# Up and down projections on TensorE in another order: two pairs of up blocks back to back, down parts in turns, no loop

### What is the reference?

```python
# attention-like stage: x is (4, 4096, 192), weight_gen is (4, 4096, 8 heads, 7 taps)
w = exp(weight_gen - max(weight_gen, -1)); w = w / (sum(w, -1) + 1e-9)
# each token: sum over its 7 latest tokens, weighted by head (24 columns of x each)
x = einsum('bshk,bskhg->bshg', w, x_unf).reshape(16384, 192)
# gated feed-forward stage: w_gate, w_val are (192, 1536), w_out is (1536, 192)
g = x @ w_gate
out = (g * (1 / (1 + exp(-g))) * (x @ w_val)) @ w_out
```

### Which lines change?

The group loop on TensorE is written out for all groups (`n` and the counts it waits for are constants). The table of runs is a new one: no runs behind the up blocks of slots 5 and 10, two runs in slots 6 and 11, the transposes between the two runs of slot 8. Inside a run, all entries work on the first pair of PSUM banks before any works on the second. The `Exp` of the later softmax chunks moves from slot 2 to slot 0 of its group. The four output tiles are placed so that a pair lies in adjacent banks, and the last group is copied, added and stored in two halves.

```diff
-RUNS_IN_SLOT = [(((-4, 1), (-3, 0)), ((-3, 1), (-2, 0))), (((-2, 1), (-1, 0)), ((-1, 1),)), (), (((0, 0),),)] + [
-    (((k, 1), (k + 1, 0)),) for k in range(8)]
+RUNS_IN_SLOT = [
+    (((-4, 1), (-3, 0)), ((-3, 1), (-2, 0))),
+    (((-2, 1), (-1, 0)), ((-1, 1),)),
+    (),
+    (((0, 0),),),
+    (((0, 1), (1, 0)),),
+    (),
+    (((1, 1), (2, 0)), ((2, 1), (3, 0))),
+    (((3, 1), (4, 0)),),
+    (((4, 1), (5, 0)), ((5, 1),)),
+    (((6, 0),),),
+    (),
+    (((6, 1), (7, 0)), ((7, 1), (8, 0))),
+]
-MAX_AT, SUB_AT, EXP_AT, SUM_AT, NORM_AT = (0, 9), (0, 10), (1, 2), (1, 7), (2, 3)
+MAX_AT, SUB_AT, EXP_AT, SUM_AT, NORM_AT = (0, 9), (0, 10), (1, 0), (1, 7), (2, 3)
...
+        def place(t):
+            return 2 * (t % 2) + t // 2
...
             def down(run):
                 for n, j, half, first in run:
                     down_waits(n, j, half, first)
-                    opens = (j, half) == (0, 0)
-                    for i in range(2):
+                for i in range(2):
+                    if any(half == 1 for _, _, half, _ in run):
+                        pe.wait_ge(bank_left, GT * (taken["runs"] - 1) + 2 * (i + 1))
+                        if i == 1 and taken["ended"]:
+                            pe.wait_ge(down_done, taken["ended"])
+                    for at, (n, j, half, first) in enumerate(run):
+                        opens = (j, half) == (0, 0)
                         for low in (False, True) if opens else (True, False):
-                            down_pass(n, j, half, i, low, enters=low != opens, leaves=low == opens)
+                            down_pass(n, j, half, i, low, enters=low != opens, leaves=low == opens,
+                                      leaves_bank=at == len(run) - 1)
...
-                if j == XT_SLOT and not final:
-                    pe.wait_ge(conv_steps, (n + 2) * NC)
-                    pe.wait_ge(hid_done, q)
                 both(up_hi[:, 2, :], tail_lo[par], stop=True)
...
-                    if j == XT_SLOT and not final:
-                        transposes(n + 1, 1 - par)
-                    for run in RUNS_IN_SLOT[j]:
+                    for at, run in enumerate(RUNS_IN_SLOT[j]):
+                        if (j, at) == (XT_SLOT, 1) and not final:
+                            pe.wait_ge(conv_steps, (n + 2) * NC)
+                            pe.wait_ge(hid_done, slot(n, j))
+                            transposes(n + 1, 1 - par)
...
-            with nc.Fori(0, (NG - 2) // PE_BODY, engines=[pe.engine], hint_back_edge=True) as it:
-                for i in range(1, PE_BODY + 1):
-                    group(PE_BODY * it + i, i % 2)
+            for n in range(1, NG - 1):
+                group(n, n % 2)
...
+            def copy_last():
+                act.wait_ge(out_copied, NG - 1)
+                for h in range(2):
+                    act.wait_ge(*((tiles_done, 1) if h == 0 else (down_done, slot(NG - 1, MT))))
+                    nc.scalar.copy(out_half[:].rearrange("p (h l d) -> p h l d", h=2, l=2)[:, h],
+                                   down_pairs[:, h, :, D:2 * D]).then_inc(half_copied, 1)
```

More of the change, by code:

```diff
@@ L106 @@
 DIFF_BANKS = (4, 5, 6, 7, 0, 1)
-PE_BODY = 6
 HALF = P // 2
@@ L171, in build @@
         down_ps = ps[:, 4 * 512:8 * 512].rearrange("p (b c) -> p b c", b=GT)
+        down_pairs = ps[:, 4 * 512:8 * 512].rearrange("p (h l c) -> p h l c", h=2, l=2)
         taps_loaded = [sem(f"taps_loaded{i}") for i in range(3)]
@@ L201, in build @@
         down_done = sem("down_done")
+        tiles_done = sem("tiles_done")
         bank_left = sem("bank_left")
@@ L267, in softmax_tiles, with bank, tiles_at @@
             return w, st, spread
-        def bank(par, j):
-            return (par + j + (j > XT_SLOT)) % 2
+        def bank(par, j, final=False):
+            return (par + j + (j > XT_SLOT and not final)) % 2
+        def place(t):
+            return 2 * (t % 2) + t // 2
+        def tiles_at(tile):
+            return tile[:].rearrange("p (l h d) -> p h l d", l=2, h=2)
         def xt_bank(g, par):
@@ L358, in _ @@
             load_last(NG - 1, 1)
-            for g in range(NG - 4, NG):
+            for g in range(NG - 4, NG - 1):
                 store(g, g % 2, FIRST_GROUP if g + FIRST_GROUP < NG else FIRST_GROUP - NG)
+            last = out_own[:, (FIRST_GROUP - 1) * GX:FIRST_GROUP * GX].rearrange("p (l h d) -> p h l d", l=2, h=2)
+            for h in range(2):
+                sp.wait_ge(out_copied, NG + h)
+                sp.dma_start(last[:, h], tiles_at(out_sb[1])[:, h]).then_inc(out_free[1], 16)
             for i in range(2):
-                sp.wait_ge(out_free[i], 16 + 16 * NG // 2)
+                sp.wait_ge(out_free[i], 16 + 16 * NG // 2 + 16 * i)
         @block.gpsimd
@@ L409, in up @@
                         pe.wait_ge(weights_lo, c)
-                q, b = slot(n, j), bank(par, j)
-                if j == XT_SLOT + 1:
+                q, b = slot(n, j), bank(par, j, final)
+                if j == XT_SLOT + 1 and not final:
                     pe.wait_ge(hid_done, q)
@@ L465, in down_waits, with down_pass @@
                     pe.wait_ge(lo_done, slot(n, j) + 1)
-            def down_pass(n, j, half, i, low, enters, leaves):
+            taken = {"runs": 0, "ended": 0}
+            def down_pass(n, j, half, i, low, enters, leaves, leaves_bank):
                 p = (i + 2 * half + 2 * (j % 2)) % GT
                 part, width = (hid_lo[j % RING], D) if low else (hid_hi[j % RING], 2 * D)
-                if enters and half == 1:
-                    pe.wait_ge(bank_left, GT * slot(n, j) + 2 * (i + 1))
                 for rows, t in ((LOWER, p), (UPPER, (p + 2) % GT)):
-                    last = nc.tensor.matmul(down_ps[:, t, 0:width], part[rows, t * P:(t + 1) * P],
+                    last = nc.tensor.matmul(down_ps[:, place(t), 0:width], part[rows, t * P:(t + 1) * P],
                                             down_w[rows, j, 0:width], start=enters and (j, half) == (0, 0),
                                             stop=leaves and (j, half) == (MT - 1, 1))
[L480 to L483, removed]
+                    closes = leaves and half == 1
+                    if closes and i == 1 and rows == UPPER:
+                        last.then_inc(down_done, 1)
+                    elif closes and (n, j) == (NG - 1, MT - 1) and rows == UPPER:
+                        last.then_inc(tiles_done, 1)
+                    elif leaves and leaves_bank:
+                        last.then_inc(bank_left, 2 if closes and i == 1 else 1)
             def down(run):
@@ L488, in down @@
                     down_waits(n, j, half, first)
-                    opens = (j, half) == (0, 0)
-                    for i in range(2):
-                        for low in (False, True) if opens else (True, False):
-                            down_pass(n, j, half, i, low, enters=low != opens, leaves=low == opens)
+                for i in range(2):
[5 more added lines that the diff above has]
+                        opens = (j, half) == (0, 0)
+                        for low in (False, True) if opens else (True, False):
+                            down_pass(n, j, half, i, low, enters=low != opens, leaves=low == opens,
+                                      leaves_bank=at == len(run) - 1)
+                taken["runs"] += 1
+                n, j, half, _ = run[-1]
+                taken["ended"] = half * (slot(n, j) + 1)
             def group(n, par, first=False, final=False):
@@ L609, in group @@
                         act.wait_ge(hid_done, q - 1)
-                    nc.scalar.activation(silu[j % 2][:], gate_ps[bank(par, j)], ACT.Silu).then_inc(silu_done, 1)
+                    nc.scalar.activation(silu[j % 2][:], gate_ps[bank(par, j, final)], ACT.Silu).then_inc(silu_done, 1)
                     if chunk is not None and (turn, j) == EXP_AT:
@@ L639, in _ @@
             hid_high(NG - 1, MT - 1, guarded=True)
-            copy_half(NG - 1)
+            copy_last()
         @block.vector
@@ L723, in add_out, with add_last @@
                 dve.wait_ge(out_free[par], 16 * (stores + 1))
-                nc.vector.tensor_tensor(out_sb[par][:].rearrange("p (t d) -> p t d", t=GT),
-                                        down_ps[:, :, 0:D], out_half[:].rearrange("p (t d) -> p t d", t=GT),
+                nc.vector.tensor_tensor(tiles_at(out_sb[par]), down_pairs[:, :, :, 0:D],
+                                        out_half[:].rearrange("p (h l d) -> p h l d", h=2, l=2),
                                         ALU.add).then_inc(out_copied, 1)
+            def add_last(par, stores):
+                dve.wait_ge(out_free[par], 16 * (stores + 1))
+                for h in range(2):
+                    dve.wait_ge(half_copied, NG + h)
+                    nc.vector.tensor_tensor(tiles_at(out_sb[par])[:, h], down_pairs[:, h, :, 0:D],
+                                            out_half[:].rearrange("p (h l d) -> p h l d", h=2, l=2)[:, h],
```

(5 more changed lines are left out.)

### Where does the old version spend its time?

The page is one execution under the profiler, slowest core; times in us unless marked ns, Lnnn a source line. Parts: engine busy times, 40 slices in busy tenths (PEclk is TensorE's granted clock), DMA queues, the critical chain, the costliest instruction groups (busy, mean ns, idle before and its releaser), DMA issues.

```text
span 1296.5 us, 33445 instructions
## 1 busy us (share of the span) xinstructions
PE 1269.7 (98%) x13467; PEld 1108.8 (86%) x13467; DVE 976.4 (75%) x1403; ACT 642.9 (50%) x1133; POOL 6.6 (1%) x14
## 2 busy tenths in 40 slices
PE   5999999999999999999999999999999999999998
PEld 3888888888888888888888888888888888888887
DVE  7977777777787777777788777887787777777743
ACT  6454555534644446545355454555454455544452
POOL 0000000000000000000000000000000000100000
PEclk9999999999999999999999999999999999999999
DMA  9111010111001110101110011101011100110000
GB/s 304 41 44 44 15 43 32 44 44 45 14 32 44 43 45 14 44 32 44 45 43 14 32 45 44 44 18 40 32 44 44 45 14 32 44 44 13 14 14 13
DMA packets 13562, 53.46 MB, mean 41 GB/s; under 512 B 1376, under 2 KB 4704, under 8 KB 13280
## 3 DMA queue, kind: packets, MB, share of 16 engines
q1 hardware_dynamic: 13408, 51.25, 11.5%
HBM read 38.66 MB, written 12.58 MB: 40 GB/s over the span
## 4 chain that ended last, share of the span: by engine, by line
PE 93%; DVE 1%; issue 1%; ACT 0%; DVEq 0%
PE ps L423 57%; PE ps L477 32%; PE ps L424 3%; DVE hid L765 1%; PE ps L394 1%; ACT silu L610 0%; DVE stat L739 0%; DVE out_sb L724 0%; ACT out_half L600 0%; DVE hid_lo L717 0%; DVE attn_main L697 0%; DVE stat L743 0%; DVE attn_tail L698 0%; DVE stat L741 0%; DVEq L764 0%
## 5 line engine op out<-in xcount | busy, mean ns | idle before, releaser
L610 ACT ACTIVATE silu<-ps 128x512 f32<-128x512 f32 x384 | 229.8, 599 | 608.3 <-PE ps L423 608.2
L765 DVE TENSOR_TENSOR hid<-ps,silu 128x512 f32<-128x512 f32 x384 | 264.7, 689 | 295.8 <-PE ps L424 216.0
L477 PE MATMUL ps<-down_w,hid_hi 64*128 64x384 f32 x3072 | 469.1, 356 | 0.0
L477 PE MATMUL ps<-down_w,hid_lo 64*128 64x192 f32 x3072 | 393.5, 252 | 0.0
L477 PEld LDWEIGHTS ps<-down_w,hid_lo 64*128 64x128 f32 x3072 | 293.4, 187 | 16.1
L477 PEld LDWEIGHTS ps<-down_w,hid_hi 64*128 64x128 f32 x3072 | 289.7, 184 | 12.2
L717 DVE TENSOR_TENSOR hid_lo<-hid,hid_hi 128x512 fp32r<-128x512 f32 x384 | 262.0, 682 | 0.1
L593 ACT CAST hid_hi<-hid 128x512 fp32r<-128x512 f32 x384 | 234.9, 612 | 2.0 <-DVE hid L765 1.9
L686 DVE TENSOR_TENSOR prod<-slab,probs 128x768 f32<-128x768 f32 x192 | 182.8, 953 | 3.9
L423 PE MATMUL ps<-xt_hi,up_hi 64*128 64x512 f32 x384 | 155.4, 405 | 9.7 <-DVE hid L765 8.6
L424 PE MATMUL ps<-xt_hi,up_hi 64*128 64x512 f32 x384 | 155.5, 405 | 0.0
(11 more groups left out here) (86 smaller groups left out, 2656.3 us busy)
## 6 DMA issues: line engine op xcount, KB each, us to landing
slab<-in_x SPq DMA_DIRECT2D x29, 960.0 KB
out<-out_sb SPq DMA_DIRECT2D x32, 384.0 KB, 2.3
probs<-in_weight_gen SPq DMA_DIRECT2D x1, 2912.0 KB, 17.2
slab<-in_x SPq DMA_DIRECT2D x2, 840.0 KB
up_raw<-in_moe_w_gate SPq DMA_DIRECT2D x4, 288.0 KB, 9.9
down_raw<-in_moe_w_out SPq DMA_DIRECT2D x2, 576.0 KB, 7.1
up_raw<-in_moe_w_val SPq DMA_DIRECT2D x4, 192.0 KB, 10.6
slab<-in_x SPq DMA_DIRECT2D x2, 288.0 KB, 4.8
```

The source lines that it names most:

```text
L477: last = nc.tensor.matmul(down_ps[:, t, 0:width], part[rows, t * P:(t + 1) * P], down_w[rows, j, 0:width], start=enters and (j, half) == ( ...
L610: nc.scalar.activation(silu[j % 2][:], gate_ps[bank(par, j)], ACT.Silu).then_inc(silu_done, 1)
L765: nc.vector.tensor_tensor(hid[j % RING][:], value_ps[bank(par, j)], silu[j % 2][:], ALU.mult).then_inc(hid_done, 1)
```

### How fast was the old version?

| what | value |
|---|---|
| time, median of 3 runs (lowest, highest) | 1297.28 us (1296.49, 1297.57) |
| profiled execution: its own time; its span | 1298.25 us; 1296.5 us |
| TensorE busy (matmuls) | 1269.7 us, 98% |
| VectorE busy | 976.4 us, 75% |
| ScalarE busy | 642.9 us, 50% |
| share of the chain that ended last on TensorE | 93% |

### Did it help?

New time over old: 0.9829, so faster.

The changed kernel takes 1274.24 us (median of 5 runs, 1274.03 to 1278.55), the kernel before 1297.57 us beside it. The ratio is 0.9829, with a 95% interval of 0.9813 to 0.9844: faster, by 23.3 us. The profiled execution of the changed kernel is its slowest (1278.55 us, span 1276.8 us); its first group's first up block starts 2.5 us later than before (22.56 us against 20.09 us), and that group takes 1.0 us longer. In that group TensorE waits 1.93 us for a product; then its granted clock is 0.50 of full speed, 1.2 GHz, from 44.2 to 47.4 us, and 1.00 again behind that. So the gain behind the first group is larger than the two spans show.

The account below looks back on a forecast made before the run. TensorE, busy for 98% of the span, was taken to bound the kernel. Terms of 4.6, 5.7, 5.0, 0.8 and 1 us summed to 17 us, of which 15 were kept: 1282 us, range 1276 to 1290 us.

Parts of the forecast that it names:

- the worth of the new table of runs: Leaving out two changes between up and down passes in each group: 1 us in all.
- Up blocks directly behind each other: Slots 5 and 6, 10 and 11: less time for other engines, so 15 us kept of the 17 us sum.
- Loop: TensorE's group loop: four back edges removed, about 1.15 us each, 4.6 us.
- Exponential: ScalarE, slot 2 to slot 0: delay of seven exponentials removed, about 0.82 us each, 5.7 us.
- Turns: Second runs of slots 0 and 1: banks left two passes earlier, 2 x 0.08 us x 31 groups, 5.0 us.
- The end: Behind the last matmul: a copy of 0.80 us and an addition of 0.96 us overlap in halves, about 0.8 us.
- the strongest case for the other side: One up-block pair makes TensorE wait 0.82 us in all 31 groups: 25 us, time 1307 us; slower by over 0.2%: 0.05.

### Why was the prediction right in direction and too small?

The kernel became 23.3 us faster, 1.7%; the forecast was 15 us. **The step that failed is the worth of the new table of runs**, which says behind which up blocks the down halves stand. The forecast put it at 1 us, for two changes between up and down that are left out, and took 2 us off again, since up blocks directly behind each other leave the other engines less time. That the table also puts one more down half between up blocks 8 and 9 was put at nothing, without a reason. With the old table put back alone the changed kernel took 1285.35 us instead of 1274.24 us: the table was worth 11.1 us, 9.6 us by the traces from group 1 to the end. The largest part of that, and of the whole gain, is the time between up blocks 8 and 9. The terms one by one:

- **Time between up blocks 8 and 9, about 7 us, the main cause, and not in the forecast.** With the old division of down halves put back everywhere the changed kernel took 1285.35 us; with the new division in slots 8 and 9 alone it took 1278.02 us. Up block 9 uses the banks of up block 8 and waits for VectorE's product of it; with one down half more between them the product is done 0.57 us ahead, where before it came 0.06 us before the start. That is 0.17 us in each of 31 groups, and a further 0.17 us in the seven groups where VectorE also works on a softmax chunk. The forecast looked at waits that the profile lists, and this one hardly counts as idle: it shows as a first pass of 0.49 us instead of 0.39 us.
- **Up blocks directly behind each other, forecast 1 us less 2 us.** With these pairs alone taken out the group took 38.89 us instead of 38.80 us: 0.09 us in each of 31 groups, 2.8 us.
- **Loop, forecast 4.6 us.** The loop written out alone gave 4.1 us (1293.87 against 1297.97 us). Right; the rows of the trace say 3.7 us over four edges, since the one taken as the measure (1.15 us) was above the others.
- **Exponential, forecast 5.7 us.** Moved alone it gave 3.6 us (1293.52 against 1297.14 us). The mechanism was right and the size off: of the 0.82 us in a group with a softmax chunk only 0.62 us are the exponential's, 4.3 us in seven groups, and 0.17 us belong to slot 8, which the exponential's place does not touch.
- **Turns (all of a run's work on one pair of banks first), forecast 5.0 us in slots 0 and 1.** Slot 0 gained 0.11 us, 3.4 us in 31 groups; slot 1 gained 0.02 us, since the last half run still follows a run directly and its second pair of banks was left two passes before. Taken out of the changed kernel the turns cost more, 9.3 us (1283.53 us), 8.2 us by the traces: the new table has such joints of two runs in slots 6 and 11 too, and there the turns keep a loss of 0.07 us each from arising.
- **The end, forecast 0.8 us.** From the last matmul row's start to the end 4.37 us instead of 5.39 us: 1.0 us, read from the traces and not tried alone.
- **The last group, not in the forecast.** It has no transposes behind it, and the changed kernel gives its up block 9 the other pair of banks, an edit that the diff above leaves out. Before, TensorE stood idle there for the product of slot 8:

```profile
1277.28 0.50 PE L423 MATMUL ps<-xt_hi,up_hi 64*128 64x512 f32 x1 [0.68 <-DVE hid L765]
```

With the old table and this edit, slots 8 and 9 of the last group took 6.42 us instead of 7.36 us before, 0.9 us less.

That the forecast missed by 8 us and not by more is partly luck: the exponential was put 2.1 us too high and the turns in slots 0 and 1 about 1 us, and this made up for some of what the table had been denied.

The waits feared at the pairs of up blocks, 25 us by the strongest case for the other side, did not come. The waits of TensorE for the product in the kernel before (us in total, times, longest) and in the changed kernel:

```profile
PE ps L423 <- DVE hid L765: 8.6, 15, 1.4
```

```profile
PE ps L449 <- DVE hid L822: 3.7, 3, 1.9
```

All three of the changed kernel lie in the first group. The distances of the groups behind it are all within 0.02 us of 38.80 us, so no such wait lengthens any of them. The split that slot 10 waits for is the nearest; in one group of the changed kernel it ends so before up block 10:

```profile
756.93 0.84 DVE L759 TENSOR_TENSOR tail_lo<-ps,tail_hi 64x256 fp32r<-64x256 f32 x2
...
758.12 0.39 PE L449 MATMUL ps<-xt_hi,up_hi 64*128 64x512 f32 x1
```

It is done at 757.77 us. With 0.35 us to spare it costs nothing.

By the traces the parts add up. From group 1 to the end the two kernels differ by 23.2 us: 0.39 us in each of 30 groups, 11.7 us; the four loop edges, 3.7 us; the exponentials, 4.3 us; the further 0.17 us of slot 8 in the seven chunk groups, 1.2 us; the last group with the output behind it, 49.01 us before and 46.65 us after, 2.4 us. Between the changed kernel and those with one part undone, the medians differ by about 1 to 1.5 us more than the traces do (11.1 against 9.6 us, 9.3 against 8.2 us). The traces leave out the start, and the medians are of other executions; which of the two it is stays open, and the smaller figures are the safer ones.

On the loop the Trainium skill, "Runtime: NRT & Kernel Launch", section "Instruction fetch mechanics", says that a taken branch breaks the sequential fetch of instructions and can stall the engine until the target has been fetched. The section gives no time for it; the trace of before shows 0.7 to 1.1 us more at each of the four edges, and none when the loop was written out. That the fetch is what TensorE waits for was not shown: at three of the four edges no DMA packet, of instructions or of data, starts while TensorE stands idle (from 537.20 to 537.69 us at one of them). The row at an edge names VectorE's product (start, us, work, idle before):

```profile
298.98 0.69 DVE L765 TENSOR_TENSOR hid<-ps,silu 128x512 f32<-128x512 f32 x1 [1.05 <-PE ps L424]
...
300.26 0.49 PE L423 MATMUL ps<-xt_hi,up_hi 64*128 64x512 f32 x1 [0.86 <-DVE hid L765]
```

The product ended at 299.67 us, 0.59 us before TensorE went on; where up block 9 really waited for one it followed after 0.06 us. So the releaser named here is not the cause, and what TensorE waits for at the edge stays open.

On the exponential the Trainium skill, "ScalarE activation tables: per-element evaluation and per-set limits", section "What a function is on this engine", puts the load between two functions of different sets at 1283 ns. The trace agrees: 1.28 us for each of the two loads.

### What carries over to other kernels?

When the bottleneck engine has several kinds of work to order, put the longest stretch of independent work where its next block waits for the newest result, and not evenly behind every block; here one more half between two blocks was worth about 7 us, at a place where the profile listed no idle time in most groups. Two accumulating runs over the same banks cost 0.07 us here at each joint where a bank was left two passes before it was entered again, and nothing where it was left four passes before; taking all of a run's work on one pair of banks first, or putting other work in between, removes it. Read distances between equal points of equal stages, not busy shares: both kernels were 98% busy.

### What did the runs show that had not been expected?

- A late release can cost without idle time in the rows: the first pass of up block 9 took 0.33 us to the next instead of 0.24 us, with the release 0.06 us ahead of it.
- One exponential among SiLUs held ScalarE for 3.56 us, of which 2.56 us were two table loads; moving it to a longer stretch hid all of it.
- A low-part pass at a joint of two runs took 0.16 us to the next one when its banks had been left two passes before, and 0.08 to 0.09 us, as elsewhere, when they had been left four passes before.
